# Chunked attention with a routed MoE on one Trainium2 core: attention laid out anew in 64x64 quadrant products, routing four tiles at a time

## The chip, the cores and the metric

One core of a Trainium2 chip runs the whole program. The metric is the device time of one execution in microseconds (us). The profile is of one execution on that core.

## What is computed

```python
# attention in chunks of 64 tokens: batch 8, 8 heads, 576 tokens, head_dim 64
scores = scale * np.matmul(q_c, k_c.transpose(0, 1, 2, 4, 3))    # 64x64 per chunk and head
attn = np.exp(scores - np.max(scores, axis=-1, keepdims=True))
attn = attn / (np.sum(attn, axis=-1, keepdims=True) + 1e-09)
x = np.matmul(attn, v_c)                                          # -> 4608 tokens x 512
# routed layer: 8 experts, one per token, 512 -> 1024 -> 512
logits = x @ w_gate;  e_idx = np.argmax(logits, axis=1)
probs = softmax(logits);  eom = 1.0 / (1.0 + np.exp(-(x @ w_output_gate)))
out[e_idx == e] = gate_w * eom * (relu(x @ w1[e]) @ w2[e])
# dense layer: 512 -> 2048 -> 512
h = x @ w_in;  g = elu(h);  return g @ w_out
```

All arrays are float32.

## The kernel before

A tile is 128 tokens: one chunk of 64 tokens from each of two batches, for all 8 heads. There are 36 tiles. The program has three parts: attention with routing over the 36 tiles, the experts over blocks of 288 or 400 tokens (`up` and `down` on TensorE, each product as three fp32r products), and the dense layer over nine groups of 512 tokens (`tile3`). The change touches only the first part; what follows it is the same text.

Each engine runs its own program, with semaphores between them. In the attention part every engine executes `iteration(it)` for it = 0, 1, 2, ..., and inside one iteration it works on several tiles at once: its newest tile n = it, and older ones n = it - 1, it - 2 and so on, in an order that is written out by hand. So the order of the code inside `iteration` is the order of each engine's queue, and the first six to eight tiles and the last ones run as straight code with a rolled loop of four tiles between them (`attention_loop`). `Tile` and `Count` only compute semaphore values for both kinds of code.

For a tile, in the kernel before:

- SyncE loads q and k token by token (2 DMAs each of 64 tokens, rows of 256 bytes) and v into the diagonal blocks of the zeroed `v_diag` (4 DMAs): `load_tile`, L311 and L319.
- TensorE transposes q and k (4 products of 128x128 each, L949 and L953). ScalarE copies q out of PSUM (`qT`), VectorE copies k (`kT`), both into zeroed buffers, so that block-diagonal operands come about.
- Scores are 8 products of 128x128 (L989), half of each of them zeros. VectorE takes the row maximum (L772) and subtracts it (L774), ScalarE takes the exponential (`probs`, L552), VectorE sums it (L729), TensorE transposes it (L1005), ScalarE copies it (`pT`), and 8 products of 128x128 with `v_diag` give the output (L976), which VectorE scales by the reciprocal of the sum into `x_tok` (L739).
- `x_tok` is transposed (L961), copied by VectorE (`xT`), multiplied with the gates with `gates` as the stationary operand (L1016), copied, transposed back (L980): the logits. A chain of short VectorE operations on 128x8 then gives `one_hot` and the scale; two bf16 products give the ranks within each expert (L998); GpSimd adds the running counts (`next_row`) and scatters the scaled rows to `rows_dram` by an indirect DMA (L406).

When the last tile is ranked, VectorE computes `table` (how many blocks each expert has). GpSimd then writes zeros behind expert 0's rows (`fill_behind`), loads the first block (`x_in<-rows_dram`), and TensorE starts on it (L1037). The first expert's eight weight pieces (`stage`, 512 KB each) are loaded and split into a high and a low part, on ScalarE (`split_hi`, L490) and VectorE (`split_lo`, L695), within attention iterations that `piece_at` names: in iterations 5 to 7 and 37 to 41.

```python
        def piece_at(it):
            if it.round_ is None and it.offset in range(FIRST - STAGES, FIRST):
                return it.offset - (FIRST - STAGES)
            if it.round_ is None and it.offset in range(ITERS - (PPE - STAGES), ITERS):
                return it.offset - (ITERS - PPE)
```

Of the kernel before, what the change touches and what calls it, by code (L numbers as in the profile page):

```python
# [27 lines left out]
UNROLL = 4  # L28
# [3 lines left out]
class Count:  # L32
# [3 lines left out]
    def __init__(self, eng, sem):  # L36
        self.eng, self.sem, self.base, self.local, self.round_, self.per_round = eng, sem, 0, 0, None, 0

    def enter(self, round_, per_round):
        self.base, self.local, self.round_, self.per_round = self.base + self.local, 0, round_, per_round  # L40

    def leave(self, rounds):
        assert self.local == self.per_round, (self.local, self.per_round)
        self.base, self.local, self.round_ = self.base + rounds * self.per_round, 0, None

    def then(self, instruction):

        instruction.then_inc(self.sem, 1)
        self.local += 1
        n = self.base + self.local  # L50
        self.eng.wait_ge(self.sem, n if self.round_ is None else self.round_ * self.per_round + n)


class Tile:


    def __init__(self, offset, round_=None):
        self.offset, self.round_ = offset, round_

    def __sub__(self, k):  # L60
        return Tile(self.offset - k, self.round_)

    def count(self, k=0, per=1):

        n = per * (self.offset + k)
        return n if self.round_ is None else self.round_ * (per * UNROLL) + n

    def slot(self, ring):
        return self.offset % ring

    def laps(self, ring, per):

        n = per * (self.offset // ring + 1)
        return n if self.round_ is None else self.round_ * (per * (UNROLL // ring)) + n

# [7 lines left out]
def moe_kernel(nc, q, k, v, w_gate, w_output_gate, w_stream, out):  # L83
    B, H, S, D = q.shape
# [19 lines left out]
    LOOKAHEAD = 6  # L104
    ITERS = TILES + LOOKAHEAD
    FIRST = 2 * UNROLL
    ROUNDS = (TILES - FIRST) // UNROLL
# [3 lines left out]
    q_v = q.rearrange("(g two) h (j t) d -> g j two t h d", two=2, t=CH)  # L111
    k_v = k.rearrange("(g two) h (j t) d -> g j two t h d", two=2, t=CH)
    v_v = v.rearrange("(g two) (r hh) (j t) d -> g j two hh t r d", two=2, t=CH, hh=2)
# [5 lines left out]
    with ctx:  # L119
# [132 lines left out]
        def attention_loop(eng, iteration, chain=None, per_round=0):  # L252

            for i in range(FIRST):
                iteration(Tile(i))
# [910 lines left out]
```

## Time and profile before

| | |
|---|---|
| median of 3 runs | 1561.97 us (1561.76 to 1562.05) |
| profiled execution, its own time | 1562.97 us |
| its span in the trace | 1561.1 us |
| TensorE matmuls busy | 1498.8 us, 96% of the span |
| weight loads on TensorE busy | 1333.7 us |
| VectorE, ScalarE, GpSimd busy | 742.2, 502.8, 183.3 us |
| mean granted TensorE clock | 0.987 of full |

Busy times overlap between engines. The duration of one matmul or weight load in the trace includes its way through the array, so that neighbours overlap: the pace of a row of matmuls is read from start to start, not from the duration. "releaser" is what ended a wait. A product of float32 operands shows as two matmuls in the trace, a float32 transposition as one.

### The profile page before, as it was taken

Reading aid. Unit: us, or ns where it says so; the run is one execution under the profiler, and the core shown is the slowest. Engines: PE = TensorE matmul, PEld = TensorE weight load, DVE = VectorE, ACT = ScalarE, POOL = GpSimd, SP = SyncE. Lnnn points to the kernel's source line nnn. Section 1 sums busy time; section 2 is a strip of 40 time slices with the busy share of each in tenths; the row PEclk is TensorE's granted clock in tenths of the full one; section 3 lists DMA queues with packets and bytes.
Section 4 is the critical chain, followed back from the end, with each engine's and each line's share of the span. In section 5 each row is a group of like instructions: output and inputs, shape, how many; then the busy total and the mean of one; then the engine's idle time right before and its main releaser. Section 6 shows DMA issues by size and latency. Waiting matters only on the chain.

```text
span 1561.1 us, 25601 instructions
## 1 busy us (share of the span) xinstructions
PE 1498.8 (96%) x8508; PEld 1333.7 (85%) x8509; DVE 742.2 (48%) x1518; ACT 502.8 (32%) x1052; POOL 183.3 (12%) x355
## 2 busy tenths in 40 slices
PE   7999998399999999999999999999999999999996
PEld 6899997399999999999988888888888888888885
DVE  6899998346344445353534333343434333343432
ACT  2554455235233334342422222222322222232221
POOL 2122223200000000000271001010101001010100
PEclk9999999699999999999999999999999999999999
DMA  6765664437443445462301001010101001010000
GB/s 141 164 156 146 155 155 137 176 132 249 130 170 126 161 148 179 153 217 78 134 1 28 27 1 54 0 54 0 54 0 40 13 0 54 0 54 0 27 0 27
DMA packets 150992, 138.12 MB, mean 88 GB/s; under 512 B 120688, under 2 KB 120688, under 8 KB 150960
## 3 DMA queue, kind: packets, MB, share of 16 engines
q1 hardware_dynamic: 127776, 70.31, 16.4%
q0 software_dynamic: 15792, 52.74, 9.7%
q10 hardware_dynamic: 7392, 14.68, 2.7%
q8 instruction: 16, 0.26, 0.1%
q14 instruction: 16, 0.13, 0.0%
HBM read 94.42 MB, written 43.01 MB: 88 GB/s over the span
## 4 chain that ended last, share of the span: by engine, by line
PE 92%; issue 2%; DVE 2%; DMA 2%; POOL 1%; ACT 1%; ACTq 0%; SPq 0%; POOLq 0%; DVEq 0%
PE bank L1027 26%; PE bank L1029 26%; PE bank L1028 26%; PE bank L989 4%; PE bank L976 3%; PE bank L1037 2%; PE bank L1016 2%; PE bank L949 1%; PE bank L1005 1%; PE bank L953 1%; PE bank L961 1%; DMA stage<-in_w_stream 0%; DMA x_in<-rows_dram 0%; POOL rows_dram L406 0%; DMA rows_dram<-x_scaled,bucket_row_u 0%
## 5 line engine op out<-in xcount | busy, mean ns | idle before, releaser
L897 DVE TENSOR_SCALAR elu<-elu 128x512 f32<-128x512 f32 x144 | 63.0, 437 | 467.6 <-ACT elu L658 467.6
L658 ACT ACTIVATE elu<-bank 128x512 f32<-128x512 f32 x144 | 86.1, 598 | 551.3 <-PE bank L1029 551.3
L1027 PE MATMUL bank<-wa_hi,h_hi 128*128 128x512 f32 x576 | 225.3, 391 | 0.0
L1029 PE MATMUL bank<-wa_hi,h_lo 128*128 128x512 f32 x576 | 224.4, 390 | 0.0
L1028 PE MATMUL bank<-wa_lo,h_hi 128*128 128x512 f32 x576 | 224.3, 389 | 0.0
L1027 PE MATMUL bank<-xs_hi,wb_hi 128*128 128x512 f32 x576 | 224.3, 389 | 0.0
L1029 PE MATMUL bank<-xs_hi,wb_lo 128*128 128x512 f32 x576 | 224.2, 389 | 0.0
L1028 PE MATMUL bank<-xs_lo,wb_hi 128*128 128x512 f32 x576 | 224.2, 389 | 0.0
L833 DVE SCALAR_TENSOR_TENSOR h_lo<-bank,h_hi 128x512 fp32r<-128x512 f32 x112 | 76.9, 690 | 164.0 <-ACT h_hi L579 163.9
L1027 PE MATMUL bank<-xs_hi,wa_hi 128*128 128x400 f32 (+1 forms) x448 | 144.7, 323 | 5.9 <-issue 5.9
L1027 PE MATMUL bank<-h_hi,wa_hi 128*128 128x400 f32 (+1 forms) x448 | 145.2, 324 | 0.4 <-DVE h_lo L833 0.4
L1029 PE MATMUL bank<-h_hi,wa_lo 128*128 128x400 f32 (+1 forms) x448 | 143.9, 321 | 0.0
L1028 PE MATMUL bank<-h_lo,wa_hi 128*128 128x400 f32 (+1 forms) x448 | 143.9, 321 | 0.0
L1028 PE MATMUL bank<-xs_lo,wa_hi 128*128 128x400 f32 (+1 forms) x448 | 143.9, 321 | 0.0
L1029 PE MATMUL bank<-xs_hi,wa_lo 128*128 128x400 f32 (+1 forms) x448 | 143.8, 321 | 0.0
L1027 PEld LDWEIGHTS bank<-wa_hi,h_hi 128*128 128x128 f32 x576 | 108.2, 188 | 26.4 <-issue 3.1
L579 ACT ACTIVATE h_hi<-bank 128x512 fp32r<-128x512 f32 x112 | 66.8, 598 | 195.9 <-PE bank L1029 187.1
L1029 PEld LDWEIGHTS bank<-wa_hi,h_lo 128*128 128x128 f32 x576 | 108.2, 188 | 22.6
L1029 PEld LDWEIGHTS bank<-xs_hi,wb_lo 128*128 128x128 f32 x576 | 108.1, 188 | 22.5
L1028 PEld LDWEIGHTS bank<-xs_lo,wb_hi 128*128 128x128 f32 x576 | 108.2, 188 | 22.3
L1027 PEld LDWEIGHTS bank<-xs_hi,wb_hi 128*128 128x128 f32 x576 | 108.1, 188 | 22.4
L1028 PEld LDWEIGHTS bank<-wa_lo,h_hi 128*128 128x128 f32 x576 | 108.2, 188 | 21.9
(150 smaller groups left out, 2318.7 us busy)
## 6 DMA issues: line engine op xcount, KB each, us to landing
stage<-in_w_stream SPq DMA_DIRECT2D x80, 512.0 KB, 3.5
x_in<-rows_dram POOLq DMA_DIRECT2D x14, 1024.0 KB, 6.1
y_dram<-y_out ACTq DMA_DIRECT2D x14, 1024.0 KB, 6.3
q_tok<-in_q SPq DMA_DIRECT2D x72, 128.0 KB, 3.2
k_tok<-in_k SPq DMA_DIRECT2D x72, 128.0 KB, 3.6
v_diag<-in_v SPq DMA_DIRECT2D x144, 64.0 KB, 2.5
rows_dram<-zeros POOLq DMA_DIRECT2D x9, 1024.0 KB, 7.6
x_in<-y_dram POOLq DMA_DIRECT2D x8, 1024.0 KB, 5.7
```

What stands on the lines that cost most here:

```text
L579: act.activation(h_hi[f % 4][:, :], mid[f % 4][:, :], ACT.Relu).then_inc(hi_made, 1)
L658: act.activation(elu_e[f % 2], mid[f % 4][:, :], ACT.Exp).then_inc(e_made, 1)
L833: dve.scalar_tensor_tensor(h_lo[f % 4][:, :], mid[f % 4][:, :], 0.0, h_hi[f % 4][:, :].bitcast(F32), ALU.max, ALU.subtract).then_inc(mid_s ...
L897: dve.tensor_scalar(elu_e[f % 2], elu_e[f % 2], 1.0, -1.0, ALU.min, ALU.add).then_inc(t_made, 1)
L949: last = pe.transpose(q_ps[:, r * P:(r + 1) * P], q_tok[s][:, r * P:(r + 1) * P], ident[:, :])
L976: last = pe.matmul(o_ps[:, r * P:(r + 1) * P], pT[:, c, r, :], v_diag[n.slot(4)][:, r, c, :], start=c == 0, stop=c == 1)
L989: last = pe.matmul(s_ps[n.slot(2)][:, r * P:(r + 1) * P], qT[:, c, r, :], kT[:, r, c, :], start=c == 0, stop=c == 1)
L1016: last = pe.matmul(r_logitsT, gates[:, kk, :], xT[:, kk, :], start=kk == 0, stop=kk == KC - 1)
L1027: pe.matmul(dst, a[0], b[0], start=first, stop=False)
L1028: pe.matmul(dst, a[0], b[1], start=False, stop=False)
L1029: return pe.matmul(dst, a[1], b[0], start=False, stop=last)
L1037: last = pe.transpose(mid[kk][:, t * P:(t + 1) * P], x_in[:, t, kk * P:(kk + 1) * P], ident[:, :])
```

## The change

- q and k come from the host already turned: for each tile one array of 128 partitions x 1024, with head_dim on the partitions (two heads of a pair on the two halves), so TensorE transposes neither, and nothing of them is copied. One DMA loads both, one loads v.
- Scores are 16 products of 64x64 per tile, each on one quadrant of the array (half of the partitions in, half of the partitions out); outputs for the two halves of the contraction lie in different PSUM banks. The attention output is 16 products of 64 rows in, 64 out and 65 columns; the 65th column of v is ones, so that the product gives the row sums too.
- No zeroed block-diagonal buffers are left.
- `xT` is copied out of PSUM by ScalarE. The logits are made with `xT` as the stationary operand and the 16 gate columns as the moving one, so they need no second transposition.
- Routing runs for a group of four tiles at once (the last two groups have two tiles), on arrays of 128x32. Parts of it move from VectorE to GpSimd (`choose`, `place`). The scale is written into `x_tok` in place, and four scatters may be under way.
- The attention part is all straight code, with 45 iterations, and `piece_at` splits weight pieces in iterations 30 to 32 and 36 to 40. SyncE loads the first three pieces behind the loads of tiles 33, 34 and 35.

```diff
-            def load_tile(n):   # per tile: 2 q, 2 k, 4 v DMAs
-                wait(sp, kT_made, n.count(-3))
...
-                wait(sp, attn_made, n.count(-3))
...
+            def load_tile(n):
+                s = n % LOADS
+                wait(sp, scores_made, n - LOADS + 1)
+                sp.dma_start(qk[s][:, :, :, :, :].rearrange("p a r c t -> p (a r c t)"), qk_t[n]).then_inc(qk_loaded[s], 16)
+                wait(sp, attn_made, n - LOADS + 1)
+                sp.dma_start(v_in[s][:, :, :, :].rearrange("p r c v -> p (r c v)"), v_1[n]).then_inc(v_loaded[s], 16)
+            for n in range(TILES):
+                load_tile(n)
+                if n >= TILES - STAGES:
+                    load_piece(n - (TILES - STAGES), n - (TILES - STAGES), 0)
+        def piece_at(it):
+            j = it - (TILES - 6) if it < TILES - 3 else it - TILES + 3
+            return j if it >= TILES - 6 and j < PPE and (j < STAGES) == (it < TILES - 3) else None
```

TensorE's iteration (waits of the parts that are left out are as in the listing of rows below):

```diff
+                    wait(pe, shifted_made, n)
                     for r in range(PAIRS):
-                        for c in range(2):
-                            last = pe.matmul(s_ps[n.slot(2)][:, r * P:(r + 1) * P], qT[:, c, r, :], kT[:, r, c, :], start=c == 0, stop=c == 1)
+                        for hh in range(2):
+                            d = slice(hh * CH, (hh + 1) * CH)
+                            for c in range(2):
+                                last = pe.matmul(s_ps[c * CH:(c + 1) * CH, hh, r, :], s[d, 0, r, c, :], s[d, 1, r, c, :], start=True, stop=True)
                     last.then_inc(scores_made, 1)
...
+                                last = pe.matmul(o_ps[c * CH:(c + 1) * CH, hh, r, :], pT[n % 2][t, r, c, :], v_in[n % LOADS][t, r, c, :], start=True, stop=True)
...
-                        last = pe.matmul(r_logitsT, gates[:, kk, :], xT[:, kk, :], start=kk == 0, stop=kk == KC - 1)
+                        last = pe.matmul(l_ps[:, n - GROUPS[g][0], :], xT[n % 2][:, kk, :], gates[:, kk, :], start=kk == 0, stop=kk == KC - 1)
```

VectorE's iteration after the change, without the group operations that lie between these:

```diff
+                if real(n):
+                    dve.wait_ge(scores_made, n + 1)
+                    dve.tensor_reduce(row_max[n % 2][:, :, :, 0], s_ps, X_AXIS, ALU.max).then_inc(max_made, 1)
+                if real(m):        # m = it - 2
+                    dve.wait_ge(attn_made, m + 1)
+                    dve.tensor_scalar(row_sum[m % 2][:, :, :, :], o_ps[:, :, :, D:V1], 1e-9, None, ALU.add).then_inc(sum_made, 1)
+                if real(n):
+                    dve.wait_ge(max_made, n + 1)
+                    wait(dve, exp_made, n - 1)
+                    dve.tensor_tensor(shifted[n % 2][:, :, :, :], s_ps, row_max[n % 2][:, :, :, :].to_broadcast([P, 2, PAIRS, CH]),
+                                      ALU.subtract).then_inc(shifted_made, 1)
+                if real(m):
+                    dve.wait_ge(sum_made, m + 1)
+                    dve.reciprocal(row_rcp[m % 2][:, :, :, :], row_sum[m % 2][:, :, :, :]).then_inc(rcp_made, 1)
+                if real(m):
+                    dve.wait_ge(rcp_made, m + 1)
...
+                    dve.tensor_tensor(x_tok[m % XR][:, :, :, :].rearrange("p r h d -> p h r d"), o_ps[:, :, :, 0:D],
+                                      row_rcp[m % 2][:, :, :, :].to_broadcast([P, 2, PAIRS, D]), ALU.mult).then_inc(x_made, 1)
+                j = piece_at(it)
+                if j is not None:
+                    split_lo(j + 1, j % STAGES, wa[0][:, j, :], wa[1][:, j, :])
```

TensorE's queue for one tile in the rolled loop of before (output, stationary and moving operand, output rows x moving columns, how many):

```order
L998 MATMUL bank<-one_hot_b,tri 128x8
L998 MATMUL bank<-one_hot_b,ones 128x8
L1005 MATMUL bank<-ident,probs 128x128 x4
L1016 MATMUL bank<-xT,gates 16x128 x4
L949 MATMUL bank<-ident,q_tok 128x128 x4
L953 MATMUL bank<-ident,k_tok 128x128 x4
L961 MATMUL bank<-ident,x_tok 128x128 x4
L976 MATMUL bank<-v_diag,pT 128x128 x8
L980 MATMUL bank<-ident,logitsT 128x16
```

And TensorE's queue after the change, an iteration of the steady part without ranks (every fourth iteration has 14 bf16 products of 128x8 for the ranks ahead of L928):

```order
L876 MATMUL psum<-qk 64x64 [waits shifted_made,qk_loaded2]
L876 MATMUL psum<-qk 64x64 x15
L887 MATMUL psum<-v_in,pT 64x65 [waits x_made,pT_read,v_loaded0]
L887 MATMUL psum<-v_in,pT 64x65 x15
L894 MATMUL psum<-ident,x_tok 128x128 [waits xT_read,x_made]
L894 MATMUL psum<-ident,x_tok 128x128 x3
L901 MATMUL psum<-ident,probs 128x128 [waits pT_read,exp_made]
L901 MATMUL psum<-ident,probs 128x128 x3
L928 MATMUL psum<-gates,xT 128x16 [waits xT_read]
L928 MATMUL psum<-gates,xT 128x16 x3
```

The eight transpositions of q and k, the transposition of the logits and 16 large products have gone; 32 small products stand in their place, and every iteration changes twice between products on a quadrant and products on the whole array.

SyncE's queue at the end of the attention loads after the change (`stage` are the weight pieces):

```order
L269 DMA v_in<-in_v 128x520 [waits attn_made]
L267 DMA qk<-in_qk_t 128x1024 [waits scores_made]
L269 DMA v_in<-in_v 128x520 [waits attn_made]
L259 DMA stage<-in_w_stream 128x1024
L267 DMA qk<-in_qk_t 128x1024 [waits scores_made]
L269 DMA v_in<-in_v 128x520 [waits attn_made]
L259 DMA stage<-in_w_stream 128x1024
```

And the place in VectorE's queue where the first two pieces are split, with iteration 31 between them:

```order
L641 TENSOR_TENSOR wa_lo<-stage,wa_hi 128x1024 [waits piece_hi]
L659 TENSOR_REDUCE row_max<-psum 128x8 [waits scores_made]
L668 TENSOR_SCALAR row_sum<-psum 128x8 [waits attn_made]
L679 TENSOR_TENSOR shifted<-psum,row_max 128x512 [waits exp_made,max_made]
L690 RECIPROCAL row_rcp<-row_sum 128x8 [waits sum_made]
L698 TENSOR_TENSOR x_tok<-psum,row_rcp 128x2x4x64 [waits scattered1,rcp_made]
L641 TENSOR_TENSOR wa_lo<-stage,wa_hi 128x1024 [waits piece_hi]
```

The first `stage` row on SyncE (piece 0) stands behind the load of v for tile 33, which waits for the attention product of tile 29, a product of iteration 31. The split of piece 0 (the first `wa_lo` row on VectorE) stands at the end of iteration 30. Before, the first three pieces were loaded behind tiles 5 to 7.

## Rows read from the trace of the kernel before

**Rows 1.** Windows: us from:to, busy per engine (instructions), TensorE clock, DMA share, GB/s

```profile
120.00:160.00 40.00, 40.00 (x345) 36.59 (x344) 36.50 (x117) 19.88 (x70) 10.84 (x32) 1.00 0.62 154
...
260.00:270.00 10.00, 6.77 (x55) 5.45 (x56) 7.94 (x31) 5.99 (x20) 4.67 (x12) 1.00 0.27 91
270.00:280.00 10.00, 1.73 (x12) 0.90 (x10) 6.98 (x30) 5.53 (x15) 5.72 (x15) 0.52 0.64 206
```

**Rows 2.** Timeline of TensorE over one tile: start us, us, what

```profile
150.33 2.05 PE L989 MATMUL bank<-kT,qT 128*128 128x128 f32 x16
152.22 0.17 PE L998 MATMUL bank<-one_hot_b,tri 128*128 128x8 bf16 x1
152.25 0.17 PE L998 MATMUL bank<-one_hot_b,ones 128*128 128x8 bf16 x1
...
152.87 1.03 PE L1016 MATMUL bank<-xT,gates 128*16 128x128 f32 x8
153.83 0.66 PE L949 MATMUL bank<-ident,q_tok 128*128 128x128 f32 x4
...
154.76 0.60 PE L961 MATMUL bank<-ident,x_tok 128*128 128x128 f32 x4
155.20 1.95 PE L976 MATMUL bank<-v_diag,pT 128*128 128x128 f32 x16
...
157.24 0.38 PE L989 MATMUL bank<-kT,qT 128*128 128x128 f32 x1
```

**Rows 3.** The last scores of attention on TensorE

```profile
253.79 2.05 PE L989 MATMUL bank<-kT,qT 128*128 128x128 f32 x16
```

**Rows 4.** Chain that ended last, from the last scatters to the experts

```profile
285.75 4.68 DMA rows_dram<-zeros
...
291.34 5.84 DMA x_in<-rows_dram
...
297.27 3.65 PE bank L1037 x16
```

**Rows 5.** Groups of weight loads, 100 to 223 us: busy us, mean ns | idle

```profile
L989 PEld LDWEIGHTS bank<-kT,qT 128*128 128x128 f32 x288 | 33.5, 192 | 0.5
L1016 PEld LDWEIGHTS bank<-xT,gates 128*16 128x16 f32 x144 | 12.5, 96 | 4.3 <-issue 3.0
```

**Rows 6.** Groups of VectorE, 100 to 223 us

```profile
L739 DVE TENSOR_TENSOR x_tok<-bank,row_rcp 128x512 f32<-128x512 f32 x18 | 12.5, 692 | 0.2
...
L772 DVE TENSOR_REDUCE row_max<-bank 128x8 f32<-128x512 f32 x18 | 12.1, 672 | 0.0
...
L731 DVE RECIPROCAL row_rcp<-row_sum 128x8 f32<-128x8 f32 x18 | 3.7, 203 | 0.6
```

**Rows 7.** A copy from PSUM on ScalarE, from the page's groups

```profile
L579 ACT ACTIVATE h_hi<-bank 128x512 fp32r<-128x512 f32 x112 | 66.8, 598 | 195.9 <-PE bank L1029 187.1
```

**Rows 8.** Groups of ScalarE, 100 to 223 us

```profile
L522 ACT ACTIVATE x_scaled<-x_tok,top 128x512 f32<-128x512 f32 x18 | 12.8, 714 | 0.0
...
L552 ACT ACTIVATE probs<-shifted 128x512 f32<-128x512 f32 x18 | 11.3, 630 | 14.0 <-DVE shifted L774 12.6 <-issue 1.4
```

**Rows 9.** DMA queue of the scatters, 100 to 223 us: packets, MB, share of 16 engines

```profile
q0 software_dynamic: 1440, 4.72, 10.8%
```

**Rows 10.** Scatter on GpSimd, 100 to 223 us

```profile
L406 POOL DMA_INDIRECT rows_dram<-x_scaled,bucket_row_u x18 | 19.0, 1056 | 6.2 <-issue 6.2
```

**Rows 11.** TensorE's first matmuls

```profile
7.90 1.09 PE L949 MATMUL bank<-ident,q_tok 128*128 128x128 f32 x4 [7.90 <-DMA k_tok<-in_k]
```

**Rows 12.** A DMA issue on SyncE, the third of tile 0: start us, us

```profile
3.58 0.64 SPq L311 DMA_DIRECT2D q_tok<-in_q  x1
```

**Rows 13.** DMA issues, page: number, KB each, median us from issue to landing

```profile
stage<-in_w_stream SPq DMA_DIRECT2D x80, 512.0 KB, 3.5
```

**Rows 14.** Splits of weight pieces, 0 to 300 us

```profile
L695 DVE TENSOR_TENSOR wa_lo<-stage,wa_hi 128x1024 fp32r<-128x1024 f32 x8 | 9.8, 1225 | 4.6 <-ACT wa_hi L490 4.5
...
L490 ACT ACTIVATE wa_hi<-stage 128x1024 fp32r<-128x1024 f32 x8 | 8.4, 1048 | 0.0
```

More of the change, by code:

```diff
@@ L27 @@
 P = 128
-UNROLL = 4
 NARROW, WIDE = 288, 400
@@ new lines, in moe_kernel @@
+        x_tok = [sb(f"x_tok{i}", [P, PAIRS, 2, D], on=part1) for i in range(XR)]
+        xT = [sb(f"xT{i}", [P, KC, P], on=part1) for i in range(2)]
+        row_max = [sb(f"row_max{i}", [P, 2, PAIRS, 1], on=part1) for i in range(2)]
+        row_sum = [sb(f"row_sum{i}", [P, 2, PAIRS, 1], on=part1) for i in range(2)]
+        row_rcp = [sb(f"row_rcp{i}", [P, 2, PAIRS, 1], on=part1) for i in range(2)]
+        logits = [sb(f"logits{i}", [P, GROUP, 2 * E], on=part1) for i in range(2)]
+        ranks = sb("ranks", [P, GROUP + 1, E], on=part1)
@@ new lines, in _ @@
+            for it in range(ITERS):
+                g = group_after(it, 5)
+                if g is not None:
+                    choose(g)
+                g = group_after(it, 7)
+                if g is not None:
+                    place(g)
+                for lag in (7, 8):
+                    g = group_after(it, lag)
+                    if g is not None:
+                        t0, t1 = GROUPS[g]
+                        half = (t1 - t0) // 2
+                        for n in range(t0 + half * (lag - 7), t0 + half * (lag - 6)):
+                            scatter(n)
@@ new lines, in iteration @@
+                for lag in (7, 8):
+                    g = group_after(it, lag)
+                    if g is not None:
+                        t0, t1 = GROUPS[g]
+                        half = (t1 - t0) // 2
+                        act.wait_ge(s_made, g + 1)
+                        for n in range(t0 + half * (lag - 7), t0 + half * (lag - 6)):
+                            act.activation(x_tok[n % XR][:, :, :, :], x_tok[n % XR][:, :, :, :], ACT.Copy,
+                                           scale=scale_at[g % 2][:, n - t0:n - t0 + 1]).then_inc(x_scaled_made, 1)
@@ L554, in _ @@
-            attention_loop(act, iteration)
+            for it in range(ITERS):
+                iteration(it)
             act.wait_ge(table_made, 1)
@@ L991, in iteration @@
-                n = it - 5
-                if real(n):
-                    wait(pe, one_hot_b_made, n.count(1))
-                    wait(pe, ranks_read, n.count())
-                    wait(pe, logits_read, min(n.offset + 2, TILES) if n.round_ is None else n.count(2))
-                    for a, m in enumerate((tri, ones)):
-                        last = pe.matmul(r_ranks[:, a * E:(a + 1) * E], m[:, :], one_hot_b[n.slot(2)][:, :], start=True, stop=True)
-                    last.then_inc(ranks_made, 1)
@@ L1000, in iteration @@
[L1000 to L1009 removed]
+                    g = next(i for i, (t0, t1) in enumerate(GROUPS) if t0 <= n < t1)
@@ L1017, in iteration @@
[L1017 to L1019 removed]
+                        last = pe.matmul(l_ps[:, n - GROUPS[g][0], :], xT[n % 2][:, kk, :], gates[:, kk, :], start=kk == 0, stop=kk == KC - 1)
+                    last.then_inc(logits_made, 1)
+            for it in range(ITERS):
+                iteration(it)
             pe.sem_inc(h_used, 4)
```

552 lines of the change are left out of this document (219 added, 333 removed).

## The prediction

> **What bounds the kernel now.** I read the stretches first. In 40 us in the middle of attention TensorE is busy for all 40 us at full clock, VectorE for 36.5 us, ScalarE for half; the DMA engines are at 62% [rows 1]. So TensorE sets the attention part, and VectorE would be the next bound right behind it. The timeline of TensorE gives the period of a tile: scores begin at 150.33 and again at 157.24, 6.91 us apart [rows 2]. Attention ends with the last scores at 253.79 [rows 3], and the experts begin at 297.27 [rows 4]. Everything behind 297.27 is the same text on both sides, so the forecast is: at what time do the experts begin after the change?
>
> I take the pace of the products from start to start [rows 2]. Scores: 16 matmuls in 152.22 - 150.33 = 1.89 us, 0.118 us each. Logits: 8 in 0.96 us, 0.120 each. Transpositions: 4 in 155.20 - 154.76 = 0.44 us. Two bf16 products of 8 columns stand 0.03 us apart. A weight load is hidden in these paces; the trace has it at 192 ns for 128 columns and 96 ns for 16 [rows 5], so a column more costs 0.86 ns and 128 columns hold the load path for 0.110 us, 64 columns for 0.055 us.
>
> **The change on TensorE, part by part.** Removed from a tile: 8 transpositions of q and k (153.83 to 154.76, 0.93 us), one of the logits (0.16), and the two product sets of 8 large products, 1.9 us each [rows 2]. In place of the product sets there are twice 16 small products. Each is two matmuls in the trace, as every float32 product there, so 32 per set.
> - What one of these 32 costs, no row shows. From below: 0.03 us, the pace of the two bf16 products [rows 2]. From above, if loads stay hidden: the 64 moving columns take half of 0.118, 0.059 us. Products on different quadrants might run at once, but a product's own two matmuls share a quadrant, and the loads of 64 columns want 0.055 us each if they go one after another. I take the middle, 0.045 us: 1.44 us per set, 2.9 us for both. Ends: 1.9 and 3.8 us.
> - Eight transpositions stay: 0.88 us.
> - Logits: 8 matmuls, now with 128 columns of weights and 16 moving. The load is the longer side: 8 x 0.110 = 0.88 us, against 0.96 now; if loads of different products overlapped it could be as low as 8 x 0.03 = 0.24 us.
> - Ranks: 14 bf16 products per four tiles, 0.03 to 0.11 us each, 0.1 to 0.4 us per tile; I take 0.25.
> - Two changes per iteration between quadrants and the whole array. If each empties the array, it costs what the last matmul of a row sticks out beyond the pace, 2.05 - 1.89 = 0.16 us [rows 2]: 0.32 us.
> Sum: 2.9 + 0.88 + 0.88 + 0.25 + 0.32 = 5.2 us per tile instead of 6.9.
>
> The Trainium skill says the same of the last point (TensorEngine Tiling, Key Properties: changing the tiling mode drains TensorE). It also says there that different tiles can execute weight loads and matmuls in parallel; by that alone the two sets would be nearer to the lower end. No row of this trace shows either.
>
> **Does another engine take over below 5.2 us?** VectorE keeps row_max, the subtraction and x_tok at 0.67 to 0.69 us, the eps on the row sums and a reciprocal at about 0.20 [rows 6], and nine small operations per four tiles at 0.2: 0.67 + 0.69 + 0.69 + 0.4 + 0.45 = 2.9 us. ScalarE has two copies out of PSUM of 0.60 us [rows 7], the exponential 0.63 and the scaling 0.71 [rows 8], and four small ones per four tiles: 2.7 us. DMA: the scatters move 0.26 MB per tile and take 10.8% of 123 us for 18 tiles, 0.74 us each [rows 9]; q and k (0.52 MB), v (0.27 MB) and the scatter are 1.05 MB, 3.0 us if larger rows are no slower. GpSimd: four scatters of 1.06 us [rows 10] and 14 small operations per four tiles, under 8 us of 21. All lie under 5.2 us. The loop through two engines does too: from the start of scores(n), the shift waits for row_max and, in VectorE's order, for the row sums of tile n - 2, that is for both product sets: 2.9 + 0.1 + 0.2 + 0.7 = 3.9 us, and then scores(n + 1) may go. TensorE has 1.3 us to spare.
>
> **The start.** TensorE began at 7.90 when the last of four loads of q and k had landed [rows 11]. Issues take 0.64 us, the third began at 3.58 [rows 12], so the first was at 2.2. Now one load of 512 KB does it, 3.5 us for such a one [rows 13]: 5.7 us. The first four iterations lack the older tiles' work: latencies alone (product set at half clock 2.9, then 0.7 and 0.7 on VectorE) give 4.4, 3.7, 4.5 and 5.0 us, 3 us less than four full ones.
>
> **The weight pieces.** Here the change adds a wait. ScalarE splits piece 0 at the end of iteration 30, and VectorE behind it. SyncE issues piece 0 only behind v of tile 33, which waits for the attention product of tile 29, and TensorE makes that in iteration 31. Queued behind the wait on VectorE are row_max and the subtraction of tile 31, for which scores(32) wait on TensorE. Counted from the shift of tile 30: TensorE is 1.1 us behind and makes scores(31) and the product of tile 29, 4.0; issue of v 0.65 [rows 12]; the piece 3.5 [rows 13], 8.2; split on ScalarE 1.05 and on VectorE 1.23 [rows 14], 10.5; the rest of row_max, sums and shift, 12.2 us instead of 5.2. The next two iterations do the same without the 1.1: 11.2 us each. Together 19 us more. Before, the same three splits lay at tiles 5 to 7 and are within the times above.
>
> **The tail,** from the last scores to the experts. Before: 297.27 - 253.79 = 43.5 us. After, in us from the last scores: shift of tile 35 at 4, its transposed probabilities 7.0, copied 7.8, then ScalarE and VectorE split a piece (to 10.1), x_tok 11.3, transposed and copied 12.6, logits 13.6, copied 13.9; two more splits that stand ahead in the queues (16.1); the five routing operations, with four of the other group between them (18.2); ranks and expert choice on GpSimd (19.4); then GpSimd first places tiles 32 and 33 and scatters both (2 + 2 x 1.06), 23.4, and places 34 and 35, 25.2. The table is 4.3 us of VectorE operations: 29.5. Zeros behind expert 0, issue 0.7 and 4.7 us, first block, 0.6 and 5.8 us [rows 4]: 41.3, with waits 42. The last scatters land by 32 and are hidden. So the tail gains 1.5 us: what batching saves, GpSimd's order and the splits give back.
>
> **Sum.** Experts begin at 5.7 + 35 x 5.2 - 3 + 19 + 42 = 245.7 us instead of 297.3: 51.6 us earlier. The profiled execution took 1562.97 us, so 1511.4; the median of the runs is 1.0 us below it: **1510 us**.
>
> **Rivals.**
> 1. *Quadrants overlap fully.* At 0.03 us per matmul the sets cost 1.9 us, the period is 4.3. VectorE, ScalarE and DMA at 2.7 to 3.0 are still below it, though the DMA engines would be 70% busy. Experts begin at 5.7 + 150.5 - 2.5 + 19 + 40 = 213: 1477 us. For it: the four consecutive products go to four different quadrants, and output banks differ for the two row halves. Against: nothing in the trace shows two matmuls or two loads at once.
> 2. *No overlap.* 0.059 us: period 6.1, start at 5.7 + 213.5 - 3.5 + 20 + 43 = 279: 1544 us.
> 3. *Slower than before.* In quadrants a weight load no longer hides behind the matmul ahead, so each costs 0.055 + 0.059 = 0.11 us. The sets take 7.3 us, the period is 9.6 us, and experts begin at about 5.7 + 336 - 5 + 25 + 47 = 409: 1674 us. Against it: in the rows of before loads of 192 ns do hide in a pace of 118 ns, on the whole array. The point from which it decides is a period of 6.6 us, 0.067 us per matmul: little above rival 2. The skill has a rule for it (TensorE: Matmul & The Clock Gate, Part 3, What overlaps and what doesn't): a weight load overlaps matmuls under way only when its row group differs. Here every second product, and the second half of each product, stays in its row group. The pace of the full array speaks against taking that rule literally.
> 4. *The change doesn't do what it says:* TensorE waits in each iteration for another engine's old tile and the period stays near 6.9. The loop of 3.9 us speaks against it.
> A doubt beside these: in the three stalls TensorE is busy for 5 of 11 us. At 6.8 of 10 us busy the clock was full, at 1.7 of 10 it was 0.52 [rows 1]. At half clock the stalls would cost up to 9 us more. I don't count it, but the range holds it. If SyncE ran ahead of my account and the stalls were not there, 19 us less.
>
> **Chances.** Forecast (period 4.8 to 5.7, 1495 to 1528 us) 0.38; rival 1 0.27; rival 2 0.18; rival 3 0.13; rival 4 0.04. Faster by over 0.2% (about what a measurement of this kernel can tell from no change): 0.84, same 0.02, slower 0.14. The range runs from between rival 1 and 15 us below it, for shorter stalls, to rival 2 with a slow clock: 1460 to 1553.
>
> **What would show it.** In the profile after: the first scores at about 5.7 us; scores 5.2 us apart with TensorE without idle time, and each set of 32 in about 1.4 us; weight loads of 64 columns near 137 ns; three iterations of 11 to 12 us, in which VectorE waits for the high half of a piece; experts at 246 us. I am wrong if a set takes under 1.1 or over 1.9 us, if TensorE waits for VectorE in the steady part, or if the pieces come in time.

## The result, and the profile after

After the change the kernel takes 1475.43 us (median of 4 runs, 1472.11 to 1487.45), before it 1562.01 (4 runs, 1561.76 to 1562.38). The ratio is 0.9455 with an interval of 0.9435 to 0.9476: 86.6 us less, where 52 were forecast. The time lies in the range, 35 us below the forecast and 2 us from the number of the first rival. The profiled execution has a span of 1472.6 us against 1561.1 before. Its experts begin at 209.30 instead of 297.27, 88.0 us earlier, so the whole gain arises ahead of them, as the forecast assumed.

The stretches of the changed kernel, in the form of [rows 1] (from:to, length, busy us of TensorE's matmuls, its weight loads, VectorE, ScalarE, GpSimd with their instructions, granted clock, DMA share, GB/s):

```profile
20.00:40.00 20.00, 18.80 (x497) 17.72 (x495) 13.76 (x36) 10.03 (x22) 2.34 (x11) 1.00 0.74 238
40.00:80.00 40.00, 36.96 (x900) 35.27 (x902) 26.57 (x82) 26.08 (x54) 17.98 (x42) 0.91 0.81 274
80.00:120.00 40.00, 34.78 (x796) 33.25 (x786) 23.45 (x69) 21.08 (x47) 15.47 (x47) 0.87 0.77 261
120.00:140.00 20.00, 9.23 (x169) 8.84 (x168) 4.47 (x10) 6.49 (x12) 4.07 (x5) 0.67 0.62 198
...
50.00:53.00 3.00, 3.00 (x81) 2.89 (x78) 2.40 (x6) 1.77 (x6) 0.20 (x1) 1.00 0.88 326
61.20:68.00 6.80, 6.80 (x128) 6.58 (x121) 4.00 (x13) 1.71 (x3) 2.86 (x8) 0.55 0.77 261
```

Before, TensorE was busy for 40.00 of 40 us at full clock. Now it has idle time everywhere, and the granted clock is 0.91 and 0.87 of full over two long stretches. VectorE has gone from 36.5 busy us of 40 to 26.6, and the DMA share from 0.62 to 0.81. So three things have to be read: what an iteration costs when nothing disturbs it, what makes TensorE idle, and what happens behind 120 us.

The timeline of TensorE answers the first two (start us, us, what, and idle us ahead of it with its releaser). L876 are the scores, L887 the attention product, L894 and L901 the transpositions of x and of the probabilities, L928 the logits:

```profile
25.25 0.69 PE L876 MATMUL psum<-qk 64*64 64x64 f32 x32
25.77 0.65 PE L887 MATMUL psum<-v_in,pT 64*64 64x65 f32 x32
26.34 0.66 PE L894 MATMUL psum<-ident,x_tok 128*128 128x128 f32 x4
26.84 0.60 PE L901 MATMUL psum<-ident,probs 128*128 128x128 f32 x4
27.27 0.96 PE L928 MATMUL psum<-gates,xT 128*128 128x16 f32 x8
28.17 0.56 PE L876 MATMUL psum<-qk 64*64 64x64 f32 x20
...
99.84 0.51 PE L887 MATMUL psum<-v_in,pT 64*64 64x65 f32 x18
102.40 0.46 PE L887 MATMUL psum<-v_in,pT 64*64 64x65 f32 x14 [2.05 <-issue]
...
106.18 1.13 PE L876 MATMUL psum<-qk 64*64 64x64 f32 x32
107.09 0.66 PE L887 MATMUL psum<-v_in,pT 64*64 64x65 f32 x16
...
120.81 0.69 PE L876 MATMUL psum<-qk 64*64 64x64 f32 x32
...
132.36 1.13 PE L876 MATMUL psum<-qk 64*64 64x64 f32 x32 [8.55 <-DVE shifted L679]
...
161.46 0.69 PE L876 MATMUL psum<-qk 64*64 64x64 f32 x32
...
209.30 3.28 PE L950 MATMUL psum<-ident,x_in 128*128 128x128 f32 x16 [24.68 <-DMA x_in<-rows_dram]
```

From 25.25 to 28.17 one iteration at full clock lasts 2.92 us, against 6.91 before [rows 2]. The 32 matmuls of the scores take 25.77 - 25.25 = 0.52 us, 0.016 us each. At half clock the same set takes 107.09 - 106.18 = 0.91 us. At 102.40 TensorE has stood still for 2.05 us in the middle of a set, where the program has no wait between two products. At 132.36, and again at 146.59 and 156.59, it waits for VectorE: the three stalls of the weight pieces. The first scores began at 6.48. A mean over the stretch between: scores 6 begin at 25.25 and scores 31 at 120.81, 3.82 us per iteration. The loads of 64 columns, forecast near 137 ns, stand in the groups of weight loads from 60 to 120 us (busy us, mean ns) with 147 for the scores and 153 for the attention product:

```profile
L876 PEld LDWEIGHTS psum<-qk 64*64 64x64 f32 x460 | 9.2, 147 | 4.4 <-issue 4.0
```

Tiles follow each other faster, so the DMA engines are fuller: 0.74 to 0.81 of their time instead of 0.62. The page of the changed kernel has in its DMA issues (KB each, median us to landing):

```profile
stage<-in_w_stream SPq DMA_DIRECT2D x80, 512.0 KB, 3.6
qk<-in_qk_t SPq DMA_DIRECT2D x36, 512.0 KB, 5.3
```

A load of 512 KB for attention lands after 5.3 us. The 3.5 us of [rows 13] don't compare with it: they are the median of all 80 weight pieces, of which 69 are loaded behind 300 us, while the experts run. The view of the kernel before from 70 to 250 us, in which SyncE issued three pieces, has:

```profile
stage<-in_w_stream SPq DMA_DIRECT2D x3, 512.0 KB, 5.0
```

For the eleven pieces up to 300 us the median was 4.4 us. So how much later a load lands because of the change, these rows don't tell; that 3.5 us was too short for a piece beside the loads of attention, they do.

**Where TensorE stops inside a set.** Before, the middle of attention was a rolled loop of four tiles; now TensorE's text is written out, 80 to 94 matmuls per iteration, each with its load. Program text comes by DMA as well, in the queue "instruction". The same view of the kernel before, 70 to 250 us, has of it (packets, MB, share of 16 engines):

```profile
q8 instruction: 2, 0.03, 0.1%
```

The same queue after, from 20 to 122 us, and in the 0.1 us from 99.9 to 100.0:

```profile
q8 instruction: 18, 0.29, 1.1%
...
q8 instruction: 1, 0.02, 60.1%
```

In the last row one packet begins and takes 0.601 x 16 x 0.1 = 0.96 us. The same view in steps of 0.1 us gives the packet ahead of each of the nine idle times between 20 and 120 us that TensorE has without a releaser (the begin is that of the step, so the distance can be up to 0.1 us less):

```
packet begins  TensorE goes on  from one to the other  idle
     20.7           23.15              2.4             0.61
     26.8           29.19              2.4             0.46
     40.7           43.01              2.3             0.31
     47.4           49.78              2.4             1.20
     52.0           54.29              2.3             0.45
     58.6           60.96              2.4             1.08
     83.2           85.56              2.4             2.60
     99.9          102.40              2.5             2.05
    113.0          115.38              2.4             0.56
```

The idle time varies from 0.31 to 2.60 us, the distance from the packet only from 2.3 to 2.5. These packets take 0.90 to 0.96 us each. Where one takes longer, TensorE goes on later too: in runs 2, 7 and 8 five packets of 1.31 to 1.68 us are followed after 2.8 to 3.2 us. From the end of the packet it is 1.2 to 1.6 us in all but one of the 68 such stops that the traces of all runs have between 20 and 160 us (the one, in run 5, has 0.9). The reading is that TensorE stops when it has used up the text that has been fetched. The idle times sum to 9.3 us, which is what the windows lack (100 - 18.80 - 36.96 - 34.78 = 9.5). Behind the stop at 60.96 TensorE works at 0.55 of full clock for 6.8 us, behind the one at 49.78 at full clock (the last two rows of the windows above); 0.59 and 0.50 stand behind those at 85.56 and 102.40.

The chain that ended last, through the first stalls and to the experts (start us, us, what):

```profile
122.42 6.13 DMA stage<-in_w_stream
128.57 1.06 ACT wa_hi L449
...
131.56 0.66 DVE shifted L679
132.36 1.13 PE psum L876 x32
...
134.78 7.71 DMA stage<-in_w_stream
...
182.80 0.96 POOL rows_dram L351
183.78 0.35 POOL lowered L328
...
197.56 4.68 DMA rows_dram<-zeros
...
203.13 6.08 DMA x_in<-rows_dram
```

Each stall runs as the forecast had it: v issued, then the piece, ScalarE's split, VectorE's split, row_max, the subtraction, scores. Only the landing of the piece is longer: 6.13, 7.71 and 3.68 us where 3.5 was taken. The periods are 11.55, 14.23 and 10.00 us.

### The profile page after: what moved, and what is told of

The parts are those of the page before. It is cut to its first block, busy times and chain, and to the rows that moved or that the text cites. A ratio compares the mean times of both kernels' runs of the same rounds, so it can differ in the third digit from the quotient of the medians.

```text
span 1472.6 us, 24919 instructions
## 1 busy us (share of the span) xinstructions
PE 1378.0 (94%) x9386; PEld 1229.0 (83%) x9387; DVE 602.4 (41%) x1065; ACT 465.0 (32%) x804; POOL 169.4 (12%) x300
## 4 chain that ended last, share of the span: by engine, by line
PE 92%; issue 2%; DMA 2%; POOL 2%; DVE 1%; ACT 0%; POOLq 0%; SPq 0%; DVEq 0%
PE psum L940 28%; PE psum L942 27%; PE psum L941 27%; PE psum L876 2%; PE psum L950 2%; PE psum L928 2%; PE psum L887 1%; PE psum L894 1%; DMA stage<-in_w_stream 1%; PE psum L901 1%; POOL rows_dram L351 0%; DMA x_in<-rows_dram 0%; DMA rows_dram<-zeros 0%; ACT wa_hi L449 0%; POOL out L437 0%
## 5 line engine op out<-in xcount | busy, mean ns | idle before, releaser
L940 PE MATMUL psum<-wa_hi,h_hi 128*128 128x512 f32 x576 | 225.3, 391 | 0.0
L942 PE MATMUL psum<-wa_hi,h_lo 128*128 128x512 f32 x576 | 224.3, 389 | 0.0
L941 PE MATMUL psum<-wa_lo,h_hi 128*128 128x512 f32 x576 | 224.2, 389 | 0.0
L942 PE MATMUL psum<-xs_hi,wb_lo 128*128 128x512 f32 x576 | 224.2, 389 | 0.0
L941 PE MATMUL psum<-xs_lo,wb_hi 128*128 128x512 f32 x576 | 224.2, 389 | 0.0
L940 PE MATMUL psum<-xs_hi,wb_hi 128*128 128x512 f32 x576 | 224.1, 389 | 0.0
L940 PE MATMUL psum<-xs_hi,wa_hi 128*128 128x400 f32 (+1 forms) x448 | 144.5, 322 | 6.4 <-issue 6.0
L940 PE MATMUL psum<-h_hi,wa_hi 128*128 128x400 f32 (+1 forms) x448 | 145.1, 324 | 0.0
L942 PE MATMUL psum<-h_hi,wa_lo 128*128 128x400 f32 (+1 forms) x448 | 143.9, 321 | 0.0
L941 PE MATMUL psum<-xs_lo,wa_hi 128*128 128x400 f32 (+1 forms) x448 | 143.8, 321 | 0.0
L940 PEld LDWEIGHTS psum<-wa_hi,h_hi 128*128 128x128 f32 x576 | 108.1, 188 | 26.6 <-issue 3.1
```

The costliest lines, as they stand in the source:

```text
L940: pe.matmul(dst, a[0], b[0], start=first, stop=False)
L941: pe.matmul(dst, a[0], b[1], start=False, stop=False)
L942: return pe.matmul(dst, a[1], b[0], start=False, stop=last)
```

## The experiments

Runs of one chip share the runs of the kernel before; its medians there were 1562.0 to 1563.4 us.

**1. One quadrant after the other** (pace of products on one and the same quadrant). In both sets, the same products in another order:

```diff
-                    for r in range(PAIRS):
-                        for hh in range(2):
-                            for c in range(2):
+                    for hh in range(2):
+                        for c in range(2):
+                            for r in range(PAIRS):
...
```

> The changed kernel with the loops of both product sets turned so that four products in a row go to the same quadrant before the next quadrant (hh, c, r). Theory: the measured 0.016 us per matmul comes from quadrants that work at the same time, so without alternation a matmul costs what 64 columns take alone, 0.053 to 0.06 us: a set takes 1.7 to 1.9 us instead of 0.52, the full-speed period is 5.2 to 5.7 us instead of 2.92, and the kernel is near 1535 us. Rival: small matmuls are simply cheap (0.016 us each whatever the quadrant): the set stays at 0.52 us.

One run took 1519.45 us. Its TensorE timeline at full clock:

```profile
60.31 1.36 PE L876 MATMUL psum<-qk 64*64 64x64 f32 x29
...
62.94 0.66 PE L894 MATMUL psum<-ident,x_tok 128*128 128x128 f32 x4
...
64.76 0.62 PE L876 MATMUL psum<-qk 64*64 64x64 f32 x9
```

The 64 matmuls of both sets take 62.94 - 60.31 = 2.63 us, 0.041 us each, against 0.017 (1.09 us for both) with the quadrants in turn; the period is 4.45 us. So the order alone is worth 1.5 us per iteration, and it is the cause of the low price. The 0.053 to 0.06 us that were expected for one quadrant by itself did not come. The price on one quadrant is lower than the 0.055 that the forecast took as the load's part: a load of 64 columns holds its quadrant for 0.041 us at most.

**2 and 3. Column halves in turn, row halves in turn.** Which of the two neighbourhoods allows the overlap? In the first, consecutive products change only the column half of the array; in the second, only the row half:

```diff
 columns:                              rows:
+for hh in range(2):                  +for c in range(2):
+    for r in range(PAIRS):           +    for r in range(PAIRS):
+        for c in range(2):           +        for hh in range(2):
```

> The changed kernel with the loops turned to hh, r, c: sixteen matmuls in a row stay in one row half of the array and alternate between the two column halves. Theory: column halves work at the same time like row halves, so two at once: 0.027 to 0.03 us per matmul, a set of about 0.9 us, period about 3.7. Rival: within one row half weight loads and matmuls don't overlap: 0.055 us or more per matmul, a set of 1.7 us or more, like one quadrant at a time.

> The changed kernel with the loops of both sets turned to c, r, hh: sixteen matmuls stay in one column half and alternate between the two row halves product by product. One quadrant at a time took 0.041 us per matmul, alternating column halves 0.023, all four 0.0165. Theory: row halves overlap like column halves, 0.023 us, period 3.3 us at full clock. Rival: the rule that only different row groups hide a weight load would make this order faster than alternating columns, near 0.0165 us.

One run each: 1484.05 and 1483.67 us. TensorE with the columns in turn, and then with the rows in turn, both at full clock:

```profile
34.30 0.80 PE L876 MATMUL psum<-qk 64*64 64x64 f32 x26
...
35.79 0.66 PE L894 MATMUL psum<-ident,x_tok 128*128 128x128 f32 x4
...
37.62 0.57 PE L876 MATMUL psum<-qk 64*64 64x64 f32 x14
```

```profile
34.49 0.80 PE L876 MATMUL psum<-qk 64*64 64x64 f32 x26
...
35.99 0.66 PE L894 MATMUL psum<-ident,x_tok 128*128 128x128 f32 x4
...
37.81 0.80 PE L876 MATMUL psum<-qk 64*64 64x64 f32 x26
```

They need 1.49 and 1.50 us for 64 matmuls, 0.023 us each (a little less than the 0.027 to 0.03 expected of the first), and both have a period of 3.32 us. The halves are alike: two quadrants in turn bring 0.041 to 0.023, all four 0.017. The rule of the Trainium skill (TensorE: Matmul & The Clock Gate, Part 3, What overlaps and what doesn't) by which a load is hidden only from a matmul in another row group would make the column order dearer than the row order. These runs show no difference. What the last step, from 0.023 to 0.017, is limited by stays open.

**4. No late loads** (where do idle time and half clock come from). From the fifth tile on, q, k and v aren't loaded; TensorE works on the tiles in the buffers. The output and the routing are others, so only the attention part is read. The text of TensorE is as long as in the changed kernel:

```diff
-                load_tile(n)
+                if n < LOADS:
+                    load_tile(n)
+                else:
+                    wait(sp, attn_made, n - LOADS + 1)
...
-                    pe.wait_ge(qk_loaded[n % LOADS], lap(n, LOADS))
+                    pe.wait_ge(qk_loaded[n % LOADS], 16)
...
```

> The changed kernel without the loads of q, k and v from the fifth tile on: later tiles compute on the data of the first four, so this part of the input is left out. Theory: TensorE's idle time in the middle of product sets, put down to issue, is waiting for its own instructions, whose 16 KB packets queue on DMA engines behind the loads. Then that idle time goes away, scores 6 to 31 take 25 x 3.05 = 76 us instead of 95.6, the clock stays full until the weight pieces, and these come faster too: about 1448 us. Rival: straight code of this length can't be fetched fast enough whatever else the DMA engines do; then the idle times stay, and the 95.6 us fall by less than 5.

The stretch from scores 6 to scores 31, in the changed kernel and then without the loads:

```profile
25.25:120.81 95.56, 86.71 (x2085) 82.64 (x2084) 60.92 (x179) 55.27 (x120) 35.95 (x98) 0.91 0.79 265
```

```profile
23.63:101.14 77.51, 77.23 (x2086) 74.24 (x2085) 61.00 (x179) 54.76 (x120) 35.89 (x98) 1.00 0.20 72
```

and these two sets of scores on TensorE without the loads:

```profile
23.63 0.69 PE L879 MATMUL psum<-qk 64*64 64x64 f32 x32
...
101.14 0.69 PE L879 MATMUL psum<-qk 64*64 64x64 f32 x32
```

The stretch takes 77.5 us instead of 95.6, where 76 were expected. TensorE is busy for 77.23 us of it at full clock; one short stop without a releaser is left, 0.26 us at 86.55. The instruction packets are as many (19 between 20 and 122 us, 18 with loads) and take about 1 us each in both. But with the loads they begin later in TensorE's own work. Counted in matmuls and weight loads that TensorE has begun, the nine packets ahead of the stops begin 15 to 175 instructions later than the same packets without the loads, 80 in the mean; the nine others of the stretch begin between 132 earlier and 68 later, 4 later in the mean.

So the loads make the text come late, and that costs 18.1 us over 25 iterations: 8.8 us of idle time against 0.3, and about 8.6 us by a mean granted clock of 0.91 against 1.00 (95.56 x 0.09). Some 1 us is left open. That a packet waits behind packets of the loads is the reading of this; when a packet was asked for, no record shows. Run 1 fits it: it has the loads, with the DMA engines at 61%, but a period of 4.45 us, and TensorE is busy for all of the 100 us from 20 to 120. The Trainium skill (Runtime: NRT & Kernel Launch, Instruction fetch mechanics) says that text comes in blocks of 16 KB by a DMA queue of the engine's own and that the cost of passing from one block to the next is mostly hidden. The size agrees (0.29 MB in 18 packets); hidden it is in this run, and in the changed kernel it is not. The three stalls stay, at 9.78, 10.42 and 9.43 us: they aren't a matter of DMA load, which only adds to them. The whole run took 1516.14 us where 1448 were expected, and says nothing on the change: by the other routing, 17 blocks of expert rows were loaded instead of 14. Its experts began at 183.55, 25.8 us earlier than with the loads.

**5. Pieces early** (are the stalls the pieces' late issue?). SyncE loads the first three pieces behind tiles 28 to 30 instead of 33 to 35; the splits stay where they are:

```diff
-                if n >= TILES - STAGES:
-                    load_piece(n - (TILES - STAGES), n - (TILES - STAGES), 0)
+                if TILES - 8 <= n < TILES - 8 + STAGES:
+                    load_piece(n - (TILES - 8), n - (TILES - 8), 0)
```

> The changed kernel, but SyncE issues the first three weight pieces behind the loads of tiles 28, 29 and 30 instead of 33, 34 and 35; the iterations that split them (30 to 32) stay. Theory: VectorE and ScalarE wait in these iterations for pieces that are issued too late (scores 31 to 34 stand 11.6, 14.2 and 10.0 us apart). Then the three periods fall to about 4.5 us each (the split itself still costs about 1.2), and the kernel gains about 22 us: 1453 us. Rival: the periods are long because two engines split a piece at a place where all others wait for them, however early it comes; then they stay over 8 us and the gain is under 8 us.

Measured 1460.87 us (1458.08 to 1464.03), ratio 0.934 (0.9324 to 0.9355): 14.6 us less than the changed kernel, where about 22 were expected. TensorE's scores of tiles 29 and 35, an interrupted set between them, and the experts:

```profile
116.99 0.69 PE L876 MATMUL psum<-qk 64*64 64x64 f32 x32
...
119.96 0.48 PE L887 MATMUL psum<-v_in,pT 64*64 64x65 f32 x4 [1.74 <-issue]
...
148.06 0.69 PE L876 MATMUL psum<-qk 64*64 64x64 f32 x32
...
198.93 3.31 PE L950 MATMUL psum<-ident,x_in 128*128 128x128 f32 x16 [24.77 <-DMA x_in<-rows_dram]
```

From scores 29 to scores 35 it takes 31.07 us instead of 47.87, 16.8 less. The long stalls are gone, so the late issue was their cause; in the third of these iterations TensorE still waits 2.46 us for VectorE's subtraction (scores 33 at 140.11). The text still comes late (1.74 us at 119.96, then half clock); whether the earlier pieces add to that isn't shown, as such stops also stand there in run 6, where the pieces come late. At the experts 10.4 us of the 16.8 arrive: in this profile scores 29 began 3.4 us later than in the changed kernel, and the tail takes 50.9 us instead of 47.8.

**6. Splits later.** The pieces stay where they are; five splits go to the ends of iterations 34 to 38 (the first three by four iterations later than in the changed kernel, the next two by one), and three go behind the table:

```diff
-            j = it - (TILES - 6) if it < TILES - 3 else it - TILES + 3
-            return j if it >= TILES - 6 and j < PPE and (j < STAGES) == (it < TILES - 3) else None
+            j = it - (TILES - 2)
+            return j if 0 <= j < PPE - STAGES else None
...
+            for j in range(PPE - STAGES, PPE):
+                split_lo(j + 1, j % STAGES, wa[0][:, j, :], wa[1][:, j, :])
...
```

> The changed kernel with its loads as they are, but the first five weight pieces are split in iterations 34 to 38 instead of 30 to 32 and 36, 37, and the last three behind the computation of the table, when ScalarE and VectorE have nothing to do. Theory (splits that come before their piece): scores 31 to 35 take 4 x 3.3 + 2 x 1.2 = 15.6 us instead of 40.7, and three splits of about 1.2 us leave the tail: experts begin at about 181 us instead of 209, the kernel takes about 1447 us. With the first theory's remainder seen in the run that loads the pieces early (waits for instructions take part of what is won) it is 1452 us. Rival: the tail is set by GpSimd's queue; then only the 25 us at most come back and nothing from the three splits.

Measured 1460.76 us (1458.03 to 1461.82), ratio 0.935 (0.9335 to 0.9366): 14.7 us less than the changed kernel, where 23 to 28 were expected. Scores (31 and 35), the products behind them and the experts on TensorE:

```profile
122.98 0.69 PE L880 MATMUL psum<-qk 64*64 64x64 f32 x32
...
139.65 0.69 PE L880 MATMUL psum<-qk 64*64 64x64 f32 x32
...
145.81 1.15 PE L891 MATMUL psum<-v_in,pT 64*64 64x65 f32 x32 [3.17 <-DVE x_tok L700]
...
150.78 0.70 PE L891 MATMUL psum<-v_in,pT 64*64 64x65 f32 x32 [1.00 <-DVE x_tok L700]
...
193.01 3.65 PE L954 MATMUL psum<-ident,x_in 128*128 128x128 f32 x16 [25.46 <-DMA x_in<-rows_dram]
```

Scores 31 to 35 take 16.7 us instead of 40.7: the three stalls are gone as expected. But from the last scores to the experts it is now 53.4 us instead of 47.8. The splits stand in the queues of ScalarE and VectorE ahead of the last tiles' exponential, scaling and subtraction, and TensorE waits 3.17 and 1.00 us for them there. Of the 24.0 us taken from the stalls, 16.3 arrive at the experts: 5.5 are lost in the tail, and scores 31 began 2.2 us later. That the three splits behind the table would shorten the tail did not come.

**7. Scatters behind places.** At the end GpSimd places the last two groups of two tiles each before it scatters these four tiles, so that none of their scatters stands ahead of a place for which the table waits:

```diff
-                    if g is not None:
+                    if g is not None and g < len(GROUPS) - 2:
...
+                if it == ITERS - 2:
+                    for n in range(TILES - 4, TILES):
+                        scatter(n)
```

> The changed kernel with GpSimd's order changed at the end: the scatters of the last four tiles are issued behind the placing of the last group instead of two before it. Theory: the table waits for GpSimd, which spends 2.7 us on two scatters ahead of the last placing; the experts begin 2.6 us earlier, 1473 us. Rival: the last scatters then land later than the zeros behind expert 0 and give it back: no difference.

Measured 1476.83 us (1475.43 to 1481.01), ratio 0.9455 (0.9434 to 0.9476): no difference that this comparison tells. On GpSimd, the last scatter and the zeros:

```profile
198.46 0.96 POOL L351 DMA_INDIRECT rows_dram<-x_tok,bucket_u  x1 [0.30 <-issue]
200.26 0.82 POOL L377 DMA_DIRECT2D rows_dram<-zeros  x1 [0.85 <-DMA rows_dram<-x_tok,bucket_u]
```

In its profile the last scores (166.32) to the experts (211.92) take 45.6 us instead of 47.8, 2.2 less. The scatters still go ahead of the zeros, which start at 200.26 and wait 0.85 us for them. That is in part what the rival of the expectation said. A gain of 2 us is smaller than what the waits for text vary by from one execution to the next (here the last scores came 4.9 us later).

**8. Both 6 and 7.**

> The two edits together (splits later and behind the table, last scatters behind the last placing). If they add: 30 us under the changed kernel, near 1445 us. If both pay for the same wait of the tail, as splits_later alone.

Measured 1458.7 us (1456.39 to 1460.01), ratio 0.9338 (0.9322 to 0.9353). That is the lowest median, 16.7 us below the changed kernel and not the 30 of the sum, but 2.1 us below run 6, with which its interval overlaps. So it is as run 6 alone, as far as the times tell. Last scores at 140.47, experts at 191.33: 50.9 us, 2.5 less than in 6, and 7 took 2.2 from the tail of the changed kernel.

## Why the prediction missed its size

The direction and the frame of the account held: everything gained lies ahead of the experts, and the weight pieces make three long periods. The likeliest case did not come. Term by term, in us at the first block of the experts:

```
term                                    forecast   measured
start of the first scores                 5.7        6.5
32 periods without a stall              163.4      119.2   (161.46 - 6.48 - 35.8)
three periods with a stall               34.6       35.8   (11.55, 14.23, 10.00)
last scores to experts                   42         47.8
experts begin                           245.7      209.3
```

- **The price of a small product, the step that failed.** I priced a matmul on a quadrant at 0.045 us, between 0.03 and 0.059. It takes 0.016. A set costs 0.52 us and not 1.44, well outside the 1.1 to 1.9 that I had named as the limits of being right. Two errors sit in it. The upper part came from counting loads as one queue for the whole array. One quadrant by itself takes 0.041 us per matmul, and four in turn work side by side (runs 1 to 3). The lower bound of 0.03 was the pace of two bf16 products, which are on the whole array; it bounds nothing on quadrants. The pace that was taken for no overlap, 0.059 us, shared by four quadrants would be 0.015 us, close to what came, but by chance: one quadrant alone takes 0.041 us (run 1), and a fourth of that is 0.010. Four in turn are 0.041 / 0.0165 = 2.5 times as fast as one, and what keeps them from four times stays open. The Trainium skill has packed tiles that speed up, 10.6 times for 16 tiles (TensorE: Matmul & The Clock Gate, Measured speedup vs the span model); the trace agrees that they do, with 2.5 times for four. I had read the rule against the overlap on that page, and not weighed this table for it. This is the first rival's mechanism, beyond the rival's own price. That its 1477 us nearly came is in part chance: its period was 4.3 us and the undisturbed one is 2.92 to 3.6, and the waits for text, which it didn't have, filled much of the difference.
- **Transpositions and logits.** 0.50 + 0.43 us against 0.88, and 0.90 against 0.88: as forecast. The ranks take 0.36 us per four tiles (97.99 to 98.35), so 0.1 per tile where I had 0.25.
- **Changes between quadrants and array.** Forecast 0.16 us each. The attention set takes 0.57 us up to the first transposition, 32 products at the pace of the scores would be 0.52; so 0.05 us at most, and nothing that can be told at the other change. The rule that a change of tiling mode drains TensorE (the Trainium skill, TensorEngine Tiling, Key Properties) costs no more than this here. The other one I cited there, that tiles execute loads and matmuls in parallel, is what runs 1 to 3 show.
- **VectorE, ScalarE and the loop.** They stay below TensorE even at a period of 2.92 us. Without loads TensorE never waits for it from 23.63 to 101.14 us, and VectorE is busy for 61.0 of 77.5 us (run 4). The forecast that TensorE would not wait for VectorE in the steady part is right.
- **TensorE without idle time.** Wrong, and this is the second step that failed: the term stood at nothing. The written-out text must be fetched, and beside the loads it comes late: 8.8 us idle and about 8.6 us by the slower clock in 25 iterations. I had counted the shares of the DMA engines, and not what else comes through them.
- **The weight pieces.** Right in mechanism and place, and 35.8 us against 34.6 in sum. That the sum agrees so well is luck: the work around the piece is shorter than forecast, by the cheap sets, and the landing longer (6.13 and 7.71 us against 3.5). The 3.5 us was the median of pieces most of which are loaded while the experts run; beside attention's loads they took 4.4 to 5.0 us before the change too. Runs 4, 5 and 6 confirm the mechanism from three sides. The slow clock, which the forecast left out of its sum as a doubt, did come: from 120 to 140 us it is 0.67 of full, and the scores at 146.59 take 0.93 us instead of 0.52; the 35.8 us hold that. Against the shorter iteration the stalls are dearer: 27 us for three periods, not the 19 of the forecast.
- **The tail.** 47.8 us against 42. The last ranks are ready at 184.4, 22.9 us after the last scores and not 19.4. GpSimd first makes the four scatters of tiles 28 to 31 (178.92 to 183.76), which the forecast left out, and only then the last expert choice. From there to the zeros it takes 13.1 us where the forecast has 10.8. The zeros and the first block take 4.68 and 6.08 us, against 4.68 and 5.84 [rows 4].
- **The chances.** The forecast's 0.38 against 0.27 for full overlap was not earned. The main argument against overlap was that a trace of whole-array products showed none, and it could not have.

## What to carry to other kernels

Products that fill a quarter of the array are best issued to all four quadrants in turn: the order of three loops alone was worth 44 us here (run 1). When a change makes an engine's work short and its text long, count the instruction packets, and expect them late where bulk loads fill the DMA engines; a stop inside a sequence without waits, a fixed time behind the end of such a packet, is its mark. The median landing time of a page covers all stages; it is to be taken from the window of the stage in question, here 4.4 to 5.0 us and not 3.5. And work that was put at the end of an iteration because it fitted there is to be placed anew once the iteration is half as long: here it cost 15 us.

## What the runs showed of the hardware

- float32 products of 64 x 64 with 64 moving columns, per matmul at full clock: 0.041 us on one quadrant, 0.023 on two in turn (either way), 0.016 to 0.017 on four. On the whole array with 128 columns it was 0.118 [rows 2].
- In 67 of 68 stops inside TensorE's text that no wait of the program explains, it goes on 1.2 to 1.6 us after an instruction packet of 16 KB has ended, and in the changed kernel 2.2 to 2.4 us after that packet began.
- Behind the stops at 60.96, 85.56 and 102.40 the granted clock is at 0.5 to 0.6 for some us: after the last of them the scores of the next iteration still take 0.91 us instead of 0.52. From scores 6 to scores 31 such stops cost as much in clock (about 8.6 us) as in waiting (8.8).
- A load of 512 KB landed in 3.4 us for the 69 weight pieces behind 300 us in the kernel before, in 4.4 us for the eleven up to 300 us, and in 5.3 us for q and k after the change. These differ in tensor and place as well as in the load of the DMA engines, so no rule follows.
